# Masks of the first three units moved from GpSimd to VectorE, and weights split straight into two f16 parts

## The diff under test

- In units 0 to 2 VectorE makes the masked copies and `Tt`, at set places of its own order; only the first half mask of level 1 of unit 0 stays on GpSimd. From unit 3 on GpSimd does as before.
- A weight step no longer goes over a PSUM bank: ScalarE scales the staged chunk straight to f16, VectorE scales the same chunk again and subtracts.
- The 27 steps are spread as 7, 8 and 6 over slots -3, -2, -1, and 6 in slot 0; the MLP's first block waits for 21 of them, and each output block of unit 0 for its own chunk.
- In slot -3 the weight steps begin at 0.45 of the slot, and unit 0's VectorE work has an order of its own; identity copies move later.
- For the first value block of unit 0 the high part is copied at piece 0 and the low part at piece 1 of block G1, not at 3 and 5.

What is left out below counts semaphore values and declares semaphores.

```diff
 
 
 MASKED = 5
+DVE_UNITS = 3
+FIRST_MASKS_AFTER = {"GA3": ["1b", "2"], "T2": ["3"], "Z2": ["4"], "Z3": ["5"]}
+DVE_MASKS_AFTER = {"Z4": ["1a"], "Z5": ["1b", "2"], "T6": ["3"], "Z6": ["4"], "P3": ["5"]}
 MASKS_AFTER = {"GA1": ["1a"], "GA3": ["1b", "2"], "P2": ["3"], "T2": ["4"], "P3": ["5"]}
 
 
 STREAMS = {"x2": (-1, ["X2"], 0.45, 0.51), "mlp": (0, None, 0.0, 1.0), "chain": (1, CHAIN, 0.0, 0.5),
            "norm": (1, NORM, 0.44, 0.8), "xT": (1, ["xT"], 0.78, 0.88), "inv": (2, None, 0.0, 1.0), "prep": (4, ["sum"], 0.1, 0.14), "eps": (4, ["eps"], 0.06, 0.09),
            "keys": (4, PREP[2:], 0.265, 0.305), "query": (4, QUERY, 0.5, 0.94)}
+FIRST_EXTRA = 0.45
+FIRST_AT = {"prep": (0.52, 0.56), "eps": (0.52, 0.56), "keys": (0.68, 0.74)}
 AHEAD = 4
 KEEP_WARM = 1
 DVE_LEAD = 0.02
 ACT_LEAD = 0.01
 POOL_LEAD = 0.06
+
+
+def pool_masks(step, u):
+
+    if u.c == 0:
+        return ("1a",) if step == "GA1" else ()
+    return MASKS_AFTER.get(step, ()) if u.c >= DVE_UNITS else ()
+
+
+def dve_masks(step, u):
+
+    if u.c == 0 and step in FIRST_MASKS_AFTER:
+        return [(which, u) for which in FIRST_MASKS_AFTER[step]]
+    owner = u if step in INV_FIRST else u.back(-1)
+    if 0 < owner.c < DVE_UNITS and step in DVE_MASKS_AFTER:
+        return [(which, owner) for which in DVE_MASKS_AFTER[step]]
+    return []
 
 
 def slot(v, body, units, extra=(), lead=0.0):
@@ -165,9 +187,12 @@
         else:
             u = Unit(v.c + ahead)
             work = [(step, u) for step in steps] if 0 <= u.c < units else []
+        if v.c == -FIRST_AHEAD:
+            start, end = FIRST_AT.get(name, (start, end))
         shift = start - (lead if name == "inv" else 0.0)
         at += [(shift + (end - start) * (i + 0.5) / len(work), n, name, step, u) for i, (step, u) in enumerate(work)]
-    at += [((i + 0.5) / len(extra), len(STREAMS), name, step, None) for i, (name, step) in enumerate(extra)]
+    begin = FIRST_EXTRA if v.c == -FIRST_AHEAD else 0.0
+    at += [(begin + (1 - begin) * (i + 0.5) / len(extra), len(STREAMS), name, step, None) for i, (name, step) in enumerate(extra)]
     for _, _, name, step, u in sorted(at, key=lambda e: e[:2]):
         body[name](step, u)
 
...
@@ -414,6 +451,13 @@
         def half_columns(x, level):
 
             return x.rearrange("p (h g w) -> p h g w", h=H, w=2 ** (level - 1))
+
+        def wait_mask(eng, u, which):
+
+            if (u.c, which) in DVE_MASK_AT:
+                eng.wait_ge(s_pm0, DVE_MASK_AT[u.c, which])
+            else:
+                eng.wait_ge(s_pm, pm(u, which))
 
...
             return wo_hi[:, rows, :].rearrange("p t n -> p (t n)"), wo_lo[:, rows, :].rearrange("p t n -> p (t n)")
 
         W_STEPS = [("weights", (n, i)) for n in range(len(W_CHUNKS)) for i in range(W_SPLIT)]
-        SET_UP = {c: W_STEPS[(c + 3) * len(W_STEPS) // 3:(c + 4) * len(W_STEPS) // 3] for c in (-3, -2, -1)}
-        SET_UP[-3] = [("diagonal", level) for level in range(4, LEVELS + 1)] + SET_UP[-3]
+        W_BEHIND = 21
+        EYES = [("diagonal", level) for level in range(4, LEVELS + 1)]
+        SET_UP = {-3: W_STEPS[:7], -2: EYES + W_STEPS[7:15], -1: W_STEPS[15:W_BEHIND], 0: W_STEPS[W_BEHIND:]}
...
@@ -530,7 +572,7 @@
             def load_w(n):
                 kind, k = W_CHUNKS[n]
                 if n >= 2:
-                    sp.wait_ge(s_wup, W_SPLIT * (n - 1))
+                    sp.wait_ge(s_wlo, W_SPLIT * (n - 1))
                 if kind == "o":
                     src = w_out.rearrange("(c t p) n -> c p t n", t=FT, p=P)[k]
                     dst = stage[:, n % 2, :].rearrange("p (t n) -> p t n", t=FT)
@@ -551,7 +593,7 @@
             load_q(Unit(1))
             load_v(Unit(0))
             load_v(Unit(1))
-            W_LOADS = {-3: (2, 3), -2: (4, 5, 6), -1: (7, 8)}
+            W_LOADS = {-3: (2,), -2: (3, 4, 5), -1: (6, 7), 0: (8,)}
             for c in range(-3, UNITS - 1):
                 if 2 <= c + 2 < UNITS:
                     load_v(Unit(c + 2))
@@ -667,9 +709,9 @@
                 elif step == "P2":
                     pool.wait_ge(s_kchi, u.count(1, 1))
                     nc.gpsimd.tensor_tensor(kc_lo[:, u.tri, :, 0:D], kc[:, :, :], kc_hi[:, u.tri, :, 0:D], ALU.subtract).then_inc(s_kclo, 1)
-                for mask in MASKS_AFTER.get(step, ()):
+                for mask in pool_masks(step, u):
                     masked(mask, u)
-                if step == "GA3":
+                if step == "GA3" and u.c >= DVE_UNITS:
                     pool.wait_ge(s_pm, pm(u, "1b"))
                     if u.back(2).exists():
                         pool.wait_ge(s_cmm, cmm(u.back(2), "TR"))
@@ -716,12 +758,15 @@
 
             def copies(step, u):
                 src = xbank(u, step)[:, :]
-                if step == "GA2":
+                if u.c == 0 and step == "GA0":
+                    for level in (2, 3):
+                        diagonal(level)
+                if step == ("GA0" if u.c == 0 else "GA2"):
                     if u.back(2).exists():
                         act.wait_ge(s_imm, imm(u.back(2), f"P{LEVELS}"))
                     odd = columns(Tm[:, u.par, :, :], 1, 1)
                     nc.scalar.copy(odd, columns(ident16, 1, 1).unsqueeze(1).to_broadcast(list(odd.shape))).then_inc(s_odd, 1)
-                if step == "P1":
+                if step == ("P2" if u.c == 0 else "P1"):
                     act.wait_ge(s_pkc, u.count(1, 1))
                     if u.back(3).exists():
                         act.wait_ge(s_cmm, cmm(u.back(3), "KU"))
@@ -817,7 +862,7 @@
                         act.wait_ge(s_hid, n - 1)
                     nc.scalar.activation(sil[:, n % 2, :], psG[:, :], ACT.Silu, scale=1.0 / W_SCALE).then_inc(s_sil, 1)
                 owner, gated = splits(u, block)
-                if gated and piece == 3:
+                if gated and piece == (0 if block == "G1" else 3):
                     n = group(owner, gated)
                     act.wait_ge(s_hid, n + 1)
                     if n >= 2:
@@ -831,13 +876,7 @@
                 kind, k = W_CHUNKS[n]
                 hi, _ = weight_parts(kind, k)
                 scale = O_SCALE if kind == "o" else g_col[:, k:k + 1]
-                k = n * W_SPLIT + i
-                if k >= 2:
-                    act.wait_ge(s_wlo, k - 1)
-                up = w_bank(k)
-                nc.scalar.activation(up[:, :], stage[:, n % 2, cols], ACT.Copy, scale=scale).then_inc(s_wup, 1)
-                act.wait_ge(s_wup, k + 1)
-                nc.scalar.copy(hi[:, cols], up[:, :]).then_inc(s_whi, 1)
+                nc.scalar.activation(hi[:, cols], stage[:, n % 2, cols], ACT.Copy, scale=scale).then_inc(s_whi, 1)
 
             def split_x(t, k):
                 loads = t.c // 2 + 1
@@ -864,8 +903,6 @@
 
             def settle():
                 act.wait_ge(s_const, 48)
-                for level in (2, 3):
-                    diagonal(level)
                 act.wait_ge(s_causal, 1)
 
             nc.scalar.preload_act_table_set("silu_and_others")
@@ -969,11 +1006,60 @@
                     nc.vector.tensor_tensor(NA_lo[:, u.tri, h:h + 3:2, :, :], src.rearrange("p (m w t) -> p m w t", m=2, w=2),
                                             NA_hi[:, u.tri, h:h + 3:2, :, :], ALU.subtract).then_inc(s_iev, 1)
 
+            def mask_of(which, u):
+                level = int(which[0])
+                hs = {"1a": slice(0, HH), "1b": slice(HH, H)}.get(which, slice(0, H))
+                if level == 1:
+                    dve.wait_ge(s_nhi, gram(u, 1 if which == "1a" else 3))
+                if level < 3 and u.back(2).exists():
+                    dve.wait_ge(s_imm, imm(u.back(2), f"P{MASKED}" if level == 1 else f"P{MASKED - 1}"))
+                elif level > 2:
+                    dve.wait_ge(s_imm, imm(u, "P1" if level == 3 else f"P{level - 2}"))
+                if level == 3:
+                    dve.wait_ge(s_tt1, u.count(1, 1))
+                mask = const16[:, level, :].unsqueeze(1).to_broadcast([P, hs.stop - hs.start, P])
+                nc.vector.tensor_tensor(Noff[:, u.par, level % 2, hs, :], NA_hi[:, u.tri, hs, 0, :], mask, ALU.mult).then_inc(s_pm0, 1)
+
+            def diagonal_of_Tt(u):
+                wait_mask(dve, u, "1a")
+                wait_mask(dve, u, "1b")
+                if u.back(2).exists():
+                    dve.wait_ge(s_cmm, cmm(u.back(2), "TR"))
+                nc.vector.tensor_tensor(Tt[:, u.par, :, :], Noff[:, u.par, 1, :, :],
+                                        ident16.unsqueeze(1).to_broadcast([P, H, P]), ALU.add).then_inc(s_tt1, 1)
+
+            def first_inv(step, u):
+
+                if step == "GA0":
+                    low_of(u, "KT")
+                evict(step, u)
+                if step == "GA3":
+                    low_of(u, "GA0")
+                if step == "P1":
+                    low_of(u, "GA1")
+                    diagonal_of_Tt(u)
+                if step == "P2":
+                    low_of(u, "GA2")
```

(55 more changed lines are left out.)

## What the kernel has to compute

```python
def _attn_ref(q, k, v, beta):                # (4, 8, 768, 48)
    k_n = k / (np.linalg.norm(k, axis=-1, keepdims=True) + 1e-06)
    for t in range(S):                       # delta rule, one state per batch and head
        y[:, :, t] = einsum('bhd,bhde->bhe', q[:, :, t], state)
        v_old = einsum('bhde,bhd->bhe', state, k_n[:, :, t])
        state = state + beta_t * outer(k_n[:, :, t], v[:, :, t] - v_old)

def _moe_ref(x, w_gate, w_val, w_out, rms_g):    # d_model 384, d_ff 1536
    xn = x / sqrt(mean(x * x) + 1e-06) * rms_g
    g = xn @ w_gate
    return (g * sigmoid(g) * (xn @ w_val)) @ w_out

def _moe2_ref(x, w_in, w_out):                   # d_ff 2048
    h = x @ w_in
    return (h * tanh(softplus(h))) @ w_out

x = _attn_ref(q, k, v, beta) as 3072 tokens x 384
out = _moe2_ref(_moe_ref(x, ...), ...)
```

## Where the time went without the edit

| | |
|---|---|
| time before, median of 3 | 1120.27 us (1118.66 to 1121.44) |
| the profiled execution's own time | 1118.61 us |
| its span in the profile | 1116.8 us |
| TensorE matmul busy | 1068.1 us, 96% |
| ScalarE busy | 644.8 us, 58% |
| VectorE busy | 536.7 us, 48% |
| GpSimd busy | 449.7 us, 40% |

### One profiled run, no edit

How to read it: one execution, slowest core, us unless ns; L and a number is a source line. 1 busy time by engine, 2 the same in 40 slices (tenths; PEclk the granted TensorE clock), 3 DMA queues, 4 the chain that set the end, 5 groups by cost and what they waited for, 6 DMA issues and landing times.

```text
span 1116.8 us, 36418 instructions
## 1 busy us (share of the span) xinstructions
PE 1068.1 (96%) x15964; PEld 829.4 (74%) x15964; DVE 536.7 (48%) x1021; ACT 644.8 (58%) x1244; POOL 449.7 (40%) x315
## 2 busy tenths in 40 slices
PE   3667999999999999999999999999999999999998
PEld 1347999999999999999999999974444444444443
DVE  6666666666666666666666653453121222212211
ACT  6897777777777777777777765464332323333322
POOL 5666666666666666666666661000000000000000
PEclk8789999999999999999999999999999999999999
DMA  4330111111111111111111000340000001010000
GB/s 140 108 114 24 32 31 32 32 32 31 32 31 31 32 31 32 31 32 32 31 31 32 17 17 10 119 161 29 29 29 29 29 4 54 1 57 1 22 8 29
DMA packets 40364, 44.47 MB, mean 40 GB/s; under 512 B 6032, under 2 KB 34320, under 8 KB 39824
## 3 DMA queue, kind: packets, MB, share of 16 engines
q1 hardware_dynamic: 40208, 42.15, 12.7%
HBM read 32.70 MB, written 9.44 MB: 38 GB/s over the span
## 4 chain that ended last, share of the span: by engine, by line
PE 91%; DVE 3%; ACT 3%; POOL 1%; issue 1%; DMA 0%; SPq 0%; DVEq 0%; ACTq 0%
PE bank L1281 26%; PE bank L1319 17%; PE bank L1334 16%; PE bank L1292 13%; PE bank L1163 3%; PE bank L1189 3%; PE bank L1205 3%; PE bank L1203 2%; PE bank L1245 1%; PE bank L1241 1%; PE bank L1222 1%; PE bank L1252 1%; POOL Noff L658 1%; PE bank L1143 1%; DVE bank L986 1%
## 5 line engine op out<-in xcount | busy, mean ns | idle before, releaser
L658 POOL TENSOR_TENSOR Noff<-NA_hi,const 128x512 f16<-128x512 f16 (+1 forms) x144 | 257.6, 1804 | 120.9 <-ACT NA_hi L714 115.2
L883 ACT ACTIVATE g_hi<-bank 128x512 f16<-128x512 f32 x96 | 57.3, 597 | 234.9 <-PE bank L1319 234.9
L1094 DVE TENSOR_TENSOR g_lo<-gg,g_hi 128x512 f16<-128x512 f32 x96 | 66.4, 692 | 258.6 <-ACT gg L886 258.5
L1281 PE MATMUL bank<-xT_hi,wg_hi 128*128 128x128 f16 x864 | 157.8, 219 | 2.9 <-DVE wo_lo L1048 2.9
L1281 PE MATMUL bank<-xT_hi,wv_hi 128*128 128x128 f16 x864 | 156.5, 220 | 2.2 <-DVE hid_lo L1040 2.2
L1281 PE MATMUL bank<-xT_lo,wg_hi 128*128 128x128 f16 x864 | 157.7, 219 | 0.0
L1281 PE MATMUL bank<-xT_hi,wg_lo 128*128 128x128 f16 x864 | 157.6, 219 | 0.0
L1292 PE MATMUL bank<-hid_hi,wo_hi 128*128 128x128 f16 x864 | 156.4, 220 | 0.2 <-DVE hid_lo L1040 0.2
L1281 PE MATMUL bank<-xT_lo,wv_hi 128*128 128x128 f16 x864 | 156.4, 219 | 0.0
L1281 PE MATMUL bank<-xT_hi,wv_lo 128*128 128x128 f16 x864 | 156.3, 219 | 0.0
L1292 PE MATMUL bank<-hid_lo,wo_hi 128*128 128x128 f16 x864 | 156.2, 219 | 0.0
(11 more groups left out here) (157 smaller groups left out, 2925.2 us busy)
## 6 DMA issues: line engine op xcount, KB each, us to landing
stage<-w_out SPq DMA_DIRECT2D x7, 768.0 KB, 4.9
k_raw<-k_tok SPq DMA_DIRECT2D x24, 192.0 KB, 2.4
q_raw<-q_col SPq DMA_DIRECT2D x48, 96.0 KB, 3.0
v_raw<-v_tok SPq DMA_DIRECT2D x24, 192.0 KB, 2.9
x_col<-x2T SPq DMA_DIRECT2D x24, 192.0 KB, 2.1
xt<-x_col SPq DMA_DIRECT2D x6, 768.0 KB, 4.3
out_col<-ot SPq DMA_DIRECT2D x5, 768.0 KB, 3.5
stage<-w_in SPq DMA_DIRECT2D x3, 1024.0 KB, 4.8
```

The lines of the kernel that those rows point to most:

```text
L658: nc.gpsimd.tensor_tensor(Noff[:, u.par, level % 2, hs, :], NA_hi[:, u.tri, hs, 0, :], mask, ALU.mult).then_inc(s_pm, 1)
L883: nc.scalar.activation(g_hi[:, x.f % 4, :], HB[x.f % 4][:, :], ACT.Mish, scale=1.0 / W_SCALE).then_inc(s_ghi, 1)
L1094: nc.vector.tensor_tensor(g_lo[:, x.f % 4, :], gg[:, x.f % 2, :], g_hi[:, x.f % 4, :], ALU.subtract).then_inc(s_glo, 1)
L1281: mm = nc.tensor.matmul(out[:, m * P:(m + 1) * P], w[:, k, f * P:(f + 1) * P], x[:, u.par, k, :], start=(k == 0 and i == 0), stop=(k == KT ...
```

## Forecast, written ahead of the run

Before the MLP, GpSimd's unbroken stretches, ScalarE and hand-overs between engines were taken to bound the kernel; later TensorE. 5.4 + 3.6 + 1.5 - 2.5 = 8.0 us off gave 1112 us, range 1104 to 1119 us.

## On the chip

Change in run time: -1.0%.

The changed kernel takes 1109.11 us (median of 4, 1108.90 to 1110.32) against 1120.66 us before: ratio 0.990, interval 0.9885 to 0.9914, so 11.5 us off. The profiled executions differ by less, a span of 1108.5 us against 1116.8 us, since the one before is among the fastest of its kernel (1118.61 us) and the one after is the slowest of its four (1110.32 us).

What follows compares the result with a forecast made beforehand.

Steps and rivals of the forecast that it cites:

- Where the change acts: Only the three slots before the MLP, ending near 92 us, and the slot after; TensorE is not the limit there.
- Masks, 5.4 us: Slots before the MLP: masks and first Tt, 15.0 us of the chain, get 36% shorter on VectorE, 5.4 us off.
- ScalarE's pass into PSUM, 3.6 us: Weight steps before the MLP: dropping the PSUM copy frees 7.3 us of chain; next waits take half, leaving 3.6 us.
- Six steps behind the MLP's start, 1.5 us: At the MLP's start: waiting for 21 weight steps instead of 27 takes 1.5 us off.
- 2.5 us back for a full VectorE and a fuller slot 0: Before the MLP VectorE gains about 20 us of operations, nearly full; slot 0 carries six more steps: 2.5 us lost.
- The way to a slower time: Before the MLP and in slot 0: VectorE's masks delay evictions and subtractions, late steps hold slot 0; near 1125 us; slower 0.10.

## Afterwards

### Why the prediction was right, and where its terms missed

The forecast was 1112 us, faster, within 1104 to 1119 us; measured 1109.11 us. The direction and the place (the three slots ahead of the MLP) were right, and the gain was 11.5 us against the 8.0 us forecast. The main cause is that two limits in that stretch were lifted together: the masked copies on GpSimd, and ScalarE's second pass over each weight chunk. Each alone brings little, and most or all of the gain is gone when either comes back. With only the masks moved the kernel takes 1117.89 us, 2.7 us off; with only the weight steps made straight it takes 1119.91 us, no difference; with both, and all 27 steps still ahead of the MLP, 1112.54 us; with six of them moved behind its start, 1109.11 us. From there, the masks put back on GpSimd cost 12.8 us (1121.92 us, since the straight weight steps are slow beside them) and the second pass put back for 21 steps 7.9 us (1116.96 us). The prediction added the two up as if each stood for itself. That its sum came within 3 us is in part luck, since neither of its two largest terms is what its part brings alone.

These kernels are not an exact table of two by two: those with masks on VectorE share the new order of VectorE's first slot, and the one with masks alone begins its weight steps at the start of that slot, where the others with moved masks begin at 0.45 of it.

**Where the change acts: right.** It was said to act only ahead of the MLP, whose start was near 90 us. The MLP starts at 80.6 us instead of 90.2 us, and 8.3 of these 9.6 us are still there at the end of the first phase and in the span.

**Masks, 5.4 us, from 1.35 us each on VectorE: the cost of one was taken too large, and what the move brings depends on the other part.** The cost came from VectorE's 0.68 us for 512 columns with one f32 operand in PSUM, and was given as a bound. A mask of 1024 columns, f16 in and out in SBUF, took 0.76 us in the mean, and the first transposed inverse, of the same shape, 0.67 us; GpSimd took 2.12 us for either. The Trainium skill, "VectorE: DVE Perf Modes", section "Mode 2×_1P", says that a tensor_tensor with 16-bit operands that lie next to each other handles two elements per cycle; the trace agrees, with 1024 such columns in the time of 512 others. The move brought 2.7 us alone (1.2 to 3.5 us by the interval) and 12.8 us on top of the straight weight steps.

**ScalarE's pass into PSUM, 3.6 us: the step that failed.** Before, ScalarE scaled a chunk into a PSUM bank and then rounded it from there to f16. The prediction took the first of these passes, 18 us in all, as what goes. What remains is one pass from SBUF, of 0.72 us where the rounding had taken 0.59 us, so some 15 us go. It let the next waits take back half of the share in the chain, and treated the gain as independent of the masks. Two things were wrong.
- While the masks are on GpSimd the saving brings nothing. In the kernel before with straight steps alone the masks and first inverses on GpSimd still hold the chain, 32% of its 82 us where they had 17.8% of 84 us. The straight subtraction is also slow beside them: the 27 subtractions took 13.4 + 11.7 + 10.8 = 35.9 us, against 6.2 + 6.2 + 6.1 = 18.5 us from PSUM, 17.4 us more of VectorE. A subtraction with GpSimd idle took 0.75 us, one during a mask up to 2.60 us, and GpSimd's own mask went from 2.12 to 2.38 us. Evictions that read one operand from PSUM stayed at 0.69 us in the middle of it. The Trainium skill, "SBUF — State Buffer", section "Who interferes with whom", states that a VectorE instruction with two inputs in SBUF contends with a GpSimd instruction that reads SBUF, and one with at most one, outside the modes that use both ports, does not; the runs agree on both sides, 1.20 to 1.51 us in the mean against 0.68 us. That the subtractions and masks slow each other is shown; how much of the missing gain is due to that, and how much to masks that would have held the chain anyway, was not separated.
- Once the masks are off GpSimd, ScalarE's second pass is the next limit and costs most of its work. With the way over PSUM put back for 21 steps in the changed kernel the time is 1116.96 us, 7.9 us more; with two passes of ScalarE but VectorE's straight subtraction 1117.99 us, 8.9 us more, for about 0.57 us of extra work in each of 21 steps, some 12 us. In that second kernel ScalarE does not wait for a bank, so it is not the two PSUM banks that cost. ScalarE was 9.8 of 10 us busy there in the middle of the second slot, and VectorE stood idle for it 3.6 + 5.4 us ahead of its gate and value subtractions.

**Six steps behind the MLP's start, 1.5 us, and 2.5 us back for a full VectorE and a fuller slot 0: both in the wrong proportion.** With all 27 steps kept ahead of the MLP the kernel takes 1112.54 us, so the move is worth 3.4 us net. VectorE did become the fullest engine, 8.6 to 9.8 of 10 us busy in each stretch from 20 to 70 us. With the 27 steps it has 3.5 us more to do before the MLP (66.0 against 62.5 us), and the MLP starts 3.6 us later. That fits a VectorE that sets the pace, so that a step taken out counts by its work there and not by the last subtraction of the chain; but ScalarE has 3.5 us more to do too, so it is argued rather than shown. What is given back after the MLP's start is 9.6 - 8.3 = 1.3 us.

**The way to a slower time** was a full VectorE holding evictions and banks. VectorE did fill, but its twenty new operations (twelve masks, five half masks, three first inverses) took 9.1 + 2.1 + 2.0 = 13.2 us instead of about 20 us. The figure of 1125 us for this way does not follow from its terms: 20 us added and 10.5 us removed give about 1130 us.

**TensorE's clock**, a rival that the prediction did not name, does not explain the gain by itself. From 10 us to the MLP's start the granted clock rose from 0.79 to 0.91. In the kernel before with straight steps alone it was 0.94 from 10 to 90 us, and the MLP still started at 90.1 us.

Two things stay open. That the first value block is split sooner was not run alone; in the trace the wait for it fell from 2.2 to 0.8 us, which is not a measured gain. And the new order of VectorE's work in the first slot was in every run with masks on VectorE, so the 2.7 us of the masks alone holds it too. With the masks on GpSimd again but this order kept, and the weight steps straight and spread, the kernel took 1121.92 us, about 2 us more than with the old order and straight steps; which of these parts costs them was not separated.

### What to carry to other kernels

In a stretch that several engines share evenly, measure a two-part change in all four combinations: here the parts brought 2.7 and 0 us alone and some 8 us together. Before taking an operand out of PSUM to save a pass, look at what GpSimd does at that time: beside its masks, VectorE's subtraction with two SBUF inputs took 1.20 to 1.51 us in the mean instead of 0.68 us. And when an engine becomes full, try taking work out of its stretch and not only off the last link of the chain: here that brought 3.4 us where 1.5 us had been counted.

### What the runs showed of the hardware

- VectorE beside GpSimd: the subtraction of 512 columns with both tensors in SBUF took 0.64 us at the least and 2.60 us at the most in the kernel before with straight steps. With one operand in PSUM, in the kernel before, all 27 took 0.64 to 0.69 us while GpSimd was full for long stretches.
- The masked copy of 1024 f16 columns took 0.76 us in the mean on VectorE and 2.12 us on GpSimd. It has two SBUF inputs as well: the longest in the changed kernel took 1.65 us, beside other work of GpSimd.
- A pass of ScalarE over 512 f32 columns in SBUF with a scale per partition took 0.70 us into PSUM and 0.72 us straight to f16, so the second pass, 0.59 us, was nearly all that going over PSUM added.
